# First half step of a fused recurrence and two MLP blocks: POOL waits for VectorE's decays of tile 11, one low half of a weight moves a tile ahead, four state copies move ahead of cosines and keys

**Profiler page.** The page is one execution under the profiler, slowest core; times in us unless marked ns, Lnnn a source line. Parts: engine busy times, 40 slices in busy tenths (PEclk is TensorE's granted clock), DMA queues, the critical chain, the costliest instruction groups (busy, mean ns, idle before and its releaser), DMA issues.

```text
span 843.8 us, 15514 instructions
## 1 busy us (share of the span) xinstructions
PE 822.9 (98%) x5446; PEld 757.1 (90%) x5446; DVE 585.4 (69%) x1080; ACT 427.8 (51%) x933; POOL 245.4 (29%) x272
## 2 busy tenths in 40 slices
PE   5889999999999999999999999999999999999998
PEld 5788998888888888888888888899999999999998
DVE  7897786777687768776874577676664655666554
ACT  4886875444444454445544466554343534334333
POOL 7885674444244415432442133200000000000000
PEclk9999999999999999999999999999999999999999
DMA  8832422322042204211312002310111110100001
GB/s 251 266 94 57 108 66 74 105 57 57 29 123 57 57 29 111 64 51 41 94 66 76 1 38 64 105 57 1 38 39 38 38 38 37 37 32 5 1 39 38
DMA packets 13778, 54.48 MB, mean 65 GB/s; under 512 B 1968, under 2 KB 2480, under 8 KB 13712
## 3 DMA queue, kind: packets, MB, share of 16 engines
q1 hardware_dynamic: 12992, 49.70, 20.6%
q0 software_dynamic: 720, 3.93, 1.2%
HBM read 44.19 MB, written 9.44 MB: 64 GB/s over the span
## 4 chain that ended last, share of the span: by engine, by line
PE 92%; ACT 3%; DVE 3%; issue 2%; ACTq 0%; DVEq 0%
PE h_ps L1298 7%; PE h_ps L1300 6%; PE h_ps L1299 6%; PE acc_pair L1298 5%; PE acc_pair L1299 5%; PE acc_pair L1300 5%; PE h_ps L1404 4%; PE score L1404 4%; PE h_ps L1406 4%; PE h_ps L1405 4%; PE score L1406 4%; PE score L1405 4%; PE acc_last L1298 3%; PE acc_last L1299 3%; PE acc_last L1300 3%; PE y_ps L1281 2%
## 5 line engine op out<-in xcount | busy, mean ns | idle before, releaser
L463 POOL TENSOR_TENSOR work<-work 128x512 f32<-128x512 f32 (+1 forms) x90 | 119.0, 1323 | 278.7 <-DVE work L996 261.8
L637 ACT ACTIVATE work<-work 128x512 f32<-128x512 f32 (+1 forms) x112 | 63.7, 569 | 138.6 <-POOL work L463 122.7
L1298 PE MATMUL h_ps<-x_hi,w_hi 128*128 128x512 f32 (+1 forms) x282 | 110.8, 393 | 2.5 <-DVE x_lo L932 1.5
L982 DVE TENSOR_TENSOR work<-work,h_ps 128x512 f32<-128x512 f32 (+1 forms) x94 | 58.5, 622 | 66.2 <-ACT work L637 65.4
L1300 PE MATMUL h_ps<-x_lo,w_hi 128*128 128x512 f32 (+1 forms) x282 | 103.6, 367 | 0.0
L1299 PE MATMUL h_ps<-x_hi,w_lo 128*128 128x512 f32 (+1 forms) x282 | 102.9, 365 | 0.0
L874 DVE RECIPROCAL inv_decay<-decay 112x128 f32<-112x128 f32 x96 | 89.6, 941 | 0.5
L644 ACT ACTIVATE g_hi<-work 128x512 fp32r<-128x512 f32 (+1 forms) x112 | 63.5, 567 | 42.7 <-DVE work L982 41.4
L1298 PE MATMUL acc_pair<-g_hi,w_hi 128*128 128x512 f32 (+1 forms) x224 | 82.3, 367 | 0.2
L1299 PE MATMUL acc_pair<-g_hi,w_lo 128*128 128x512 f32 (+1 forms) x224 | 80.8, 361 | 0.0
L1300 PE MATMUL acc_pair<-g_lo,w_hi 128*128 128x512 f32 (+1 forms) x224 | 80.7, 360 | 0.0
(11 more groups left out here) (233 smaller groups left out, 2405.5 us busy)
## 6 DMA issues: line engine op xcount, KB each, us to landing
v_all<-val SPq DMA_DIRECT2D x24, 576.0 KB, 3.7
raw<-qka SPq DMA_DIRECT2D x46, 291.0 KB, 4.8
block_out<-x SPq DMA_DIRECT2D x6, 768.0 KB, 6.2
x_in<-block_out SPq DMA_DIRECT2D x6, 768.0 KB, 4.3
raw<-wb SPq DMA_DIRECT2D x12, 384.0 KB, 3.3
out<-raw POOLq DMA_DIRECT2D x5, 768.0 KB, 3.5
stage_own<-wa SPq DMA_DIRECT2D x6, 384.0 KB, 7.4
x<-wa SPq DMA_DIRECT2D x6, 384.0 KB, 6.6
```

Of the source, the lines that this page charges most:

```text
L463: nc.gpsimd.tensor_tensor(frac[:, cols], turns[:, cols], whole[:, cols], ALU.subtract).then_inc(S["frac_done"], 1)
L637: nc.scalar.activation(cosine[:, cols], frac[:, cols], ACT.Sin, scale=-TURN if half and t < POOL_FRAC else TURN).then_inc(S["cos_done"], 1)
L982: nc.vector.tensor_tensor(gated[:, cols], cosine[:, cols], h, ALU.mult).then_inc(S["g_done"], 1)
L1298: mm(ps, w_hi[:, w_at], xh, start=first, stop=False, skip_group_check=shared)
```

**Starting point.**

- median of 3 runs: 845.21 us (845.06 to 845.71)
- profiled execution: its own time, its span: 845.51 us, 843.8 us
- TensorE matmul busy: 822.9 us (98%)
- VectorE, ScalarE, POOL busy: 585.4, 427.8, 245.4 us
- mean granted TensorE clock: 0.997

**Reference program.**

```python
# recurrence over 768 steps, 4 batches x 8 heads, head dim 48
for t in range(S):
    state = alpha[:, :, t, :, None] * state + np.einsum('bhd,bhe->bhde', k[:, :, t], v[:, :, t])
    y[:, :, t] = np.einsum('bhd,bhde->bhe', q[:, :, t], state)
x = y.transpose(0, 2, 1, 3).reshape(B * S, H * D)          # 3072 x 384
h = x @ w_in; g = h * np.cos(h); x = g @ w_out             # 384 -> 2048 -> 384
h = np.maximum(np.maximum(x @ w1, x @ w2), x @ w3)         # 384 -> 768
out = h @ w2_out                                           # 768 -> 384
```

**Patch.** POOL no longer waits for the sixth scan in tile 11; in tile 10, before the low half of weight 14, it waits until the fifth end-of-chunk copy of decays is done, which VectorE makes in tile 11 after its reciprocal. VectorE makes the low half of weight 11 in tile 8, after its reciprocal there, and no longer in tile 9. ScalarE copies the states of tiles 6 to 9 before the keys and the cosine of their tile; until now only that of tile 6 stood before the cosine.

```diff
 # POOL, first half step
-                if i in (2, 11):
-                    pool.wait_ge(S["scan_done"], {2: 4, 11: 6}[i])
+                if i == 2:
+                    pool.wait_ge(S["scan_done"], 4)
+                if i == 10:
+                    pool.wait_ge(S["mid_done"], PAIRS + 1)
                 if i in POOL_LOW_AT:
                     low_weights(POOL_LOW_AT[i])
 # ScalarE, first half step
                 rounded(i)
                 if i > 4:
                     g_high(i - 1, True)
+                if 5 < i < 10:
+                    first_state(OUTPUT_AT[i])
                 if i in (3, 8, 14):
                     split_keys(*{3: (0, 2), 8: (0, 3), 14: (1, 0)}[i])
-                if i == 6:
-                    first_state(FIRST_UNITS)
                 cosines(i, True)
-                if i in OUTPUT_AT and i != 6:
+                if i in OUTPUT_AT and i > 9:
                     first_state(OUTPUT_AT[i])
 # VectorE, first half step
-            low0 = {1: (5,), 3: (7,), 6: (9,), 7: (10,), 9: (11,)}
+            low0 = {1: (5,), 3: (7,), 6: (9,), 7: (10,), 8: (11,)}
```

**Forecast.** Up to about 66 us the ScalarE and VectorE loop through the tiles was to bound the kernel, then TensorE without a stop. 1.9 + 1.4 + 0.2 = 3.5 us took 845.2 to 841.7 us, range 840.9 to 843.7.

**Outcome.** Run time stayed within half a per cent, down by 0.38%.

The changed kernel takes 842.04 us (median of 7 runs, 841.54 to 842.80) against 845.33 us for the kernel before (7 runs, 845.02 to 845.79). The ratio is 0.9962, with a 95% interval of 0.9950 to 0.9974: 3.3 us faster. The profiled execution took 842.18 us, its span is 840.5 us, against 843.8 us.

The account below looks back on a forecast made before the run.

Parts of the forecast that it names:

- With POOL standing still the product is freed and VectorE comes 4 us earlier: VectorE's 112x4 product and the copy behind it: some 0.2 us, the product having taken 3.53; VectorE about 4 us earlier.
- TensorE takes back only its stop for a state, 1.9 us: TensorE's 1.98 us stop behind tile 12's fraction, cosine and state: it can take back only this stop, 1.9 us.
- The drop of the granted clock goes with the stop, 1.4 us: Right behind the stop, clock 0.53 and 0.61: 26 matmuls take about 2.6 us, not 4, at full clock; 1.4 us more.
- The moved low half and the states, 0.2 us: Weight 11's low half a tile ahead ends a shorter TensorE stop; with states ahead of cosines, worth perhaps 0.2 us.
- What TensorE gains before 66 us is kept to the end: From about 66 us TensorE works without a stop, so its earlier gains are kept to the end.
- The strongest way to the other side: Weight 11's low half meets POOL's of weight 12, held some 3 us; TensorE loses its clock: 847 us; slower overall 0.06.
- the case for which the prediction had 843.2 us: The half-way case: only TensorE's stop goes and the clock still drops, 843.2 us; no chance of its own given.

Follow-up runs that it names:

- one execution with a stop of 2.14 us: The changed kernel with POOL's pause taken out again (it waits for the sixth scan in tile 11, as before): 845.36 us, ratio 1.0002.

**Why the prediction was right.**

The main cause of the measured 3.3 us is POOL's pause. In the kernel before, VectorE's product of 112x4 elements in tile 11 took 3.53 us, and the copy behind it 0.77 us, because POOL ran low halves of weights back to back beside them; with the pause they took 0.10 and 0.16 us. The pause alone, without the moved low half of weight 11 and the moved states, gives 842.01 us; those two moves without the pause give 845.36 us, no gain over the kernel before.

The prediction added three terms, 1.9 us for a stop of TensorE, 1.4 us for its clock and 0.2 us for the two moves, to 3.5 us. Point by point:

- With POOL standing still the product is freed and VectorE comes 4 us earlier: right. The fraction behind it starts at 61.43 us in place of 65.49.
- TensorE takes back only its stop for a state, 1.9 us: right in kind, somewhat small. The stop of 1.98 us near 66 us went, and the hidden product of tile 14 starts 2.39 us earlier (67.92 to 65.53 us). Of the rest, 0.28 us is a run of TensorE ahead of it that starts earlier (the accumulation that started at 60.35 us starts at 60.07 us), and 0.07 us is the slower way from the score product to the hidden product behind the stop (1.10 us, against 1.03 us without the stop).
- The drop of the granted clock goes with the stop, 1.4 us: right in this pair of traces, where 1.50 us appear between the hidden products of tiles 14 and 15, in which the clock of before was mostly at 1.2 GHz. It is not a sure companion: in one execution with a stop of 2.14 us the clock stayed up behind it and had been 0.70 at 24 to 28 us. In three others it fell. Between two executions of that same program, with the drop and without, counted from a product near 43 us, it cost 1.51 us at tile 16 and 1.13 us at the next hidden product.
- The moved low half and the states, 0.2 us: neither shown nor refuted. With the pause alone the kernel took 842.01 us, with all three 842.04 us, and the runs of each spread over more than 1 us; without the pause the two moves gave a ratio of 1.0002 (0.9993 to 1.0012). In the traces, one of each and counted from the same product near 43 us, the changed kernel is 0.15 us ahead of the pause alone at tile 14, and the moves without the pause gain nothing there. TensorE's stop of 1.22 us for the low half of weight 11 ended, waits of 0.46 and 0.42 us for states became one of 0.32 us for keys, and a stop of 1.50 us for POOL's g_lo took their place. That g_lo comes at 59.30 us, as before at 59.29: VectorE's low half of weight 11 now falls into POOL's low half of weight 12, which takes 3.67 us in place of 2.10, and POOL gets most of this back behind it (its q_dec takes 0.64 us in place of 1.59).
- What TensorE gains before 66 us is kept to the end: not all of it, and the sum lacked this. The 3.89 us at the hidden product of tile 16 become 3.47 us at the next one. The gain lets TensorE run into the low half of tile 14's gate, for which it did not wait before. The same 0.4 us are lost in the execution with the stop of 2.14 us and no drop of the clock behind it (3.85 us between these two products, against 3.47 us where the clock dropped), so the loss belongs to what the clock gives back.
- That the sum of 3.5 us came so near 3.3 us is in part luck: the term of the stop was 0.5 us too small, and this loss of 0.4 us was left out.
- The strongest way to the other side, the moved low half held for 3 us by POOL: it did not happen. It took 0.89 us, and POOL was the one that was held. In no profiled execution did the stop go and the clock still drop behind its place, the case for which the prediction had 843.2 us.

The Trainium skill, SBUF — State Buffer, "Who interferes with whom", says that a VectorE instruction with both inputs in SBUF contends with a POOL instruction that reads SBUF. Its "Summary: rules for kernel authors" says that the second one to issue fully blocks until the first is done. The trace agrees that one blocks the other: 3.53 us beside POOL's work, 0.10 us without it. It differs on how long: a POOL instruction here takes 0.70 to 0.75 us, and the product stayed behind five of them, so the measured 3.53 us decide.

**What to carry to other kernels.**

Look for tiny instructions with large times: 448 elements that took 3.53 us on VectorE while POOL worked without a gap were a hold, not work, and a wait of 0.9 us on the engine with slack took 4 us of waiting from the one without. Before moving work off a visible stop, ask which other engine ends the wait next; here a stop of 1.22 us came back as one of 1.50 us, with nothing won that the times can show. Compare traces from a common event ahead of the change and not from their origin, since the origins here differed by up to 1.7 us, half the effect.

**What the runs showed of the hardware.**

- The product on VectorE was held past several instructions of POOL, not only the one in flight: 3.53 us beside five instructions in a row, in all four executions with POOL's unbroken work (3.53, 3.53, 3.53 and 3.52 us). With POOL's pause one tile later, behind its next g_lo, the product was held 1.45 us. In both cases it went through where one POOL instruction met the next, with one instruction left before POOL's pause or its next kind of work, and the copy behind it was held as long as that one ran (0.76 to 0.78 us). Why it goes through at some such places and not at others stays open.
- The hold goes both ways: the low half on VectorE took 0.89 us while the three parts of POOL's low half of weight 12 took 3.67 us in place of 2.10.
- TensorE's clock: a drop to half speed came behind the stop of about 2 us in three of four profiled executions. Behind stops of 1.49 to 1.50 us near 60 us the clock stayed at 1.00 in three of three. Near 24 us all eight have a stop of 1.47 or 1.48 us, and in two of them a drop followed it (0.70 at 24 to 28 us in one, 0.60 in the changed kernel with three states put back behind the cosines); so the length of the stop alone does not decide.
- The early drop costs little by the product near 43 us: from the stop near 24 us it came after 19.44 and 19.34 us in these two, after 19.27 to 19.29 us in the six others. What it costs at the end is not shown. Of the kernels with a pause, 10 runs with a mean clock of 0.997 or 0.998 have a median of 842.8 us and 12 runs with 1.000 one of 842.0 us, but where the clock dropped in these runs is known for one alone, which took 841.44 us.
